# A gated-attention and two-layer expert kernel: token groups of 512, weights stationary in both down projections, layers written out

## The chip, the cores and the metric

The kernel runs on one core of a Trainium2 chip. The metric is the device time of one execution in microseconds (us). The core has TensorE (PE, matrix products; its weight loads are shown as PEld), VectorE (DVE), ScalarE (ACT), GpSimd (POOL) and SyncE (SP), which here issues the DMAs. Each engine runs its own list of instructions in order and waits for the others on counting semaphores.

## The reference

All data is float32. An attention with a decayed state gives 3072 tokens of 384 channels; two feed-forward layers with different activations follow.

```
# B=4 batches, H=8 heads, S=768 steps, D=48
f = 1/(1+exp(-f_logit))
for t in range(S):
    state = f[t][:,None]*state + outer(k[t], v[t])     # 48x48 per head
    y[t]  = q[t] @ state
x = y as [B*S=3072, H*D=384]
h = x @ moe_w_in          # 384 -> 2048
x = (max(h,0) + log1p(exp(-|h|))) @ moe_w_out          # 2048 -> 384
h = x @ moe2_w_in
g = h if h>=1, 0 if h<=-1, else (h+1)**2/4
out = g @ moe2_w_out      # [3072, 384]
```

## The kernel before, in words

**Products.** Every product of the two feed-forward layers is made three times: each operand is kept as a coarse part (`hi`, float32r) and the rest (`lo`, float32r), and `three` (L415 to L418) adds hi·hi, hi·lo and lo·hi in one PSUM bank.

**Groups.** The 3072 tokens are cut into 8 groups of `GT` = 384 in each layer. A layer's inner width 2048 is cut into `FT` = 16 slices t. For a group and a slice, `up` (L420) makes `h_ps[t % 2]` (128 inner channels x 384 tokens) with 9 matmuls; ScalarE and VectorE make the activation from it (`activate`, `log`, `gated`), store its two parts (`split_hi` L599, `split_lo` L742), and `down` (L434) takes them with 9 matmuls into three PSUM banks `y_ps`. In layer 0 `down` keeps the weights stationary and the tokens move; in layer 1 the activations are stationary and the 384 output channels of `w_out` move, so that the output comes out token by token.

**Order.** PE's list for a group is a row of slots 2 to 17 (`SLOTS`): in slot s it holds `up(s)`, `down(s-2)`, then attention work. The last two slots of a group already hold `up` 0 and 1 of the next. ScalarE and VectorE have lists with the same slots (bodies at L663 and L850): VectorE's slot s is `gated(s-1)`, attention work, `split_lo(s-1)`. There are two `h_ps`, two `gate`, `g_hi`, `g_lo` buffers; `up(t+2)` waits for `gated(t)`, `down(t)` for `split_lo(t)`. At the end of a group `copy_y` (L601 on ScalarE, L745 on VectorE) empties `y_ps` into `y_sb`, and SP stores it; only then may the next group's `down(0)` run.

**Attention.** It is done in 24 units of 128 tokens, three to a group, while the feed-forward part of the group before runs. `ahead` (L184) puts a unit's steps in slots: `PREP` gives four preparing steps, `MAIN` = (3, 7, 11) the slot in which its first of five main steps stands. VectorE's share is in `prep` (L750: step 1 is one addition L756 and four scans L761; step 3 is L771, L773 and L776) and `main` (L779: step 1 masks the scores, step 2 updates the state, step 4 is the split of x, L812). GpSimd multiplies by the results (L387, L390). The first group's units are done in a prologue with an order of its own (`first_group`, L204), together with splitting the first layer's weights.

**Loops.** `groups` (L158) runs groups 0 to 5 of each layer in a hardware loop of three rounds of two groups, on every engine, with waits on values that are worked out from the loop's register; groups 6 and 7 are written out. A second run of both layers follows under a condition (`once_more`, L168) that isn't met here.

**Between the layers.** Layer 0 stores each group of y to `x_mid` in DRAM (layout group, partition, then 3 x 384), layer 1 loads it back and splits it (`split_x_in`). The second layer's weights are loaded and split in layer 0's last group.

Of the kernel before, what the change touches and what calls it, by code (L numbers as in the profile page):

```python
# [1 line left out]

# [24 lines left out]
CHUNKS = S // P  # L27
# [7 lines left out]
ACT = mybir.ActivationFunctionType  # L35


def build(nc, qkf, v, w, out, x_mid):


    with ExitStack() as ctx:
# [13 lines left out]
        x_hi = sb("x_hi", [P, 2, KT, GT], F32R)  # L55
        x_lo = sb("x_lo", [P, 2, KT, GT], F32R)
        x_in = sb("x_in", [P, KT, GT])
        y_sb = sb("y_sb", [P, KT, GT])
        soft = sb("soft", [P, 2, GT])
        gate = sb("gate", [P, 2, GT])  # L60
        g_hi = sb("g_hi", [P, 2, GT], F32R)
        g_lo = sb("g_lo", [P, 2, GT], F32R)

        qkf_sb = sb("qkf_sb", [P, UNITS, 3, PAIRS, P])
        v_sb = sb("v_sb", [P, UNITS, DM])
        dec = sb("dec", [P, PAIRS, P])
        inv = sb("inv", [P, UNITS, PAIRS, P])
# [26 lines left out]
        unit_in = [sem(f"unit_in{j}") for j in range(UNITS)]  # L94
# [73 lines left out]
        def once_more(eng, general, prologue, body):  # L168
            eng.wait_ge(flagged, 1)
            flag = eng.value_load(too_much[0:1, 0:1], min_val=0, max_val=1)  # L170
            with eng.If(flag != 0):
                general()
                prologue()
                groups(eng, (2, 3), body)

        def count(layer):

            return FT * GROUPS * ((layer + 1) // 2)

        def from_memory(layer, last):  # L180

            return layer % 2 == 0 if last else layer >= 1

        def ahead(layer, g, half, last, slot, prep, main):  # L184

            if layer == 0 and not last:
                for j in range(UNITS):
                    if 0 <= slot - MAIN[j] < STAGES:
                        main(g + 1, 1 - half, j, slot - MAIN[j])
                for slots, j, n in PREP:  # L190
                    if slot in slots and not (n == 2 and isinstance(g, int)):
                        prep(g + n, j, slots.index(slot))

        def nothing(*_):
            pass

        def banks(u):


            if isinstance(u, int) and u == 1:  # L200
                return h_ps[0], h_ps[1], y_ps[0]
            return a_ps, b_ps, c_ps

        def first_group(prep, main, split_w):  # L204


            for s in range(3):
                prep(0, 0, s)
            prep(0, 1, 0)
            prep(0, 0, 3)  # L210
            prep(0, 1, 1)
            main(0, 0, 0, 0)
            prep(0, 1, 2)
            prep(0, 2, 0)
            main(0, 0, 0, 1)
            prep(0, 1, 3)
            prep(0, 2, 1)
            split_w(0)
            split_w(1)
            main(0, 0, 1, 0)  # L220
            prep(0, 2, 2)
            main(0, 0, 0, 2)
            prep(0, 2, 3)
            main(0, 0, 1, 1)
            split_w(2)
            split_w(3)
            main(0, 0, 0, 3)
            main(0, 0, 0, 4)
            main(0, 0, 2, 0)
            split_w(4)  # L230
            main(0, 0, 1, 2)
            split_w(5)
            main(0, 0, 2, 1)
            split_w(6)
            split_w(7)
            split_w(8)
            main(0, 0, 1, 3)
            main(0, 0, 1, 4)
            split_w(9)
            split_w(10)  # L240
            prep(1, 0, 0)
            main(0, 0, 2, 2)
            main(0, 0, 2, 3)
            main(0, 0, 2, 4)
            prep(1, 0, 1)
            split_w(11)
            split_w(12)
            prep(1, 0, 2)

        def rest_of_first(prep, split_w):  # L250

            prep(1, 0, 3)
            for m in range(13, FT):
                split_w(m)
# [14 lines left out]
        def _(sp):  # L269
            def load_unit(g, j):  # L270
                u = UNITS * g + j
                for half in range(2):
                    sp.dma_start(qkf_sb[64 * half:64 * half + D, j].rearrange("p a b t -> p (a b t)"),
                                 qkf[bass.ds(2 * u + half, 1)].rearrange("a d n -> (a d) n")
                                 ).then_inc(unit_in[j], 16)
                sp.dma_start(v_sb[:, j, :], v[bass.ds(u, 1)].rearrange("a t n -> (a t) n")).then_inc(unit_in[j], 16)
# [6 lines left out]
            def load_x(g):  # L283
                sp.dma_start(x_in[:].rearrange("p k t -> p (k t)"),
                             x_mid[bass.ds(g, 1)].rearrange("a p n -> (a p) n")).then_inc(x_in_s, 16)

            def prologue():
                sp.sem_inc(y_sb_free, 16)
                sp.sem_inc(y_ps_free, KT)
                for j in range(UNITS):  # L290
                    sp.wait_ge(qk_padded, j + 1)
                    sp.wait_ge(f_padded, j + 1)
                    load_unit(0, j)
# [3 lines left out]
                load_unit(1, 0)  # L297
                for m in range(RAW, FT):
                    if m in (12, 15):
                        j = 1 if m == 12 else 2  # L300
                        sp.wait_ge(ya_done, j + 1)
                        load_unit(1, j)
                    load_w(m)

            def body(layer, g, half, last):
                G = GROUPS * layer + g
                if layer == 0 and not isinstance(g, int):

                    for j in range(UNITS):
                        sp.wait_ge(ya_done, UNITS * (g + 1) + j + 1)  # L310
                        load_unit(g + 2, j)
                if from_memory(layer, last):
                    ahead_of = g + 1 if not last else 0
                    before = GROUPS * (layer if last else layer - 1)
                    sp.wait_ge(y_sb_free, 16 * (before + ahead_of + 2))
                    sp.wait_ge(xlo_done, UNITS * (G + 1))
                    load_x(ahead_of)
                if layer % 2 == 0 and isinstance(g, int):
                    start = FT * (layer + 1)
                    for m in range(start + RAW, start + FT) if last else range(start, start + RAW):  # L320
                        load_w(m)
                sp.wait_ge(y_ps_free, KT * (G + 2))
                y = y_sb[:].rearrange("p k t -> p (k t)")
                if layer % 2 == 0:
                    sp.dma_start(x_mid[bass.ds(g, 1)].rearrange("a p n -> (a p) n"), y).then_inc(y_sb_free, 16)
# [3 lines left out]
                if layer == 3 and last:  # L329
                    sp.wait_ge(y_sb_free, 16 * (4 * GROUPS + 1))  # L330

            def general():
                per_batch = 16 * (1 + PAIRS * 2 * CHUNKS)
                sp.wait_ge(gen_ready, 1)
                with sp.Fori(0, B) as b:
# [9 lines left out]
                    for half in range(2):  # L345
                        sp.wait_ge(gen_x, 2 * b + half + 1)
                        sp.dma_start(x_mid[bass.ds(2 * b + half, 1)].rearrange("a p n -> (a p) n"),
                                     y_sb[:].rearrange("p k t -> p (k t)")).then_inc(gen_stored, 16)
                sp.wait_ge(gen_stored, 16 * (GROUPS + 1))

            def again():
                load_x(0)
# [8 lines left out]
            groups(sp, (0, 1), body)  # L361
            sp.wait_ge(y_sb_free, 16 * (2 * GROUPS + 1))
# [4 lines left out]
        def _(pool):  # L367
            for j in range(UNITS):
# [13 lines left out]
            def prep(g, j, s):  # L382
                u = UNITS * g + j
# [7 lines left out]

            def split_w(m):
# [5 lines left out]
            def prologue():  # L398
                first_group(prep, nothing, split_w)
                rest_of_first(prep, split_w)  # L400

            def body(layer, g, half, last):
                for slot in SLOTS:
                    ahead(layer, g, half, last, slot, prep, nothing)
                if layer == 0 and last:
                    split_w(2 * FT - 2)
                    split_w(2 * FT - 1)

            prologue()
            groups(pool, (0,), body)  # L410


        @block.tensor
        def _(pe):
# [4 lines left out]

            def up(layer, G, t, par):  # L420

                slice_split(pe, FT * layer + t)
                if t == 0:
                    pe.wait_ge(xlo_done, UNITS * (G + 1))
                n = FT * G + t
                if not (isinstance(n, int) and n < 2):
# [533 lines left out]
```

## Time and profile before

| what | value |
|---|---|
| runs shown | 984.26, 984.65 and 2411.18 us; median 984.65 |
| profiled execution, span from its first to its last instruction | 980.0 us |
| around that span, against the median | 4.6 us |
| PE busy | 950.8 us, 97% of the span |
| DVE, ACT, POOL busy | 552.1, 477.0, 87.6 us |
| mean granted TensorE clock | 0.985 |
| DMA | 46.62 MB, mean 48 GB/s |

The span is what the sums are made against. [...]

### The profile page before, as it was taken

To read this page: it belongs to the slowest core of one execution; us is meant where nothing else is said; L and a number is where in the kernel's file an instruction comes from. 1 tells how busy PE (TensorE), PEld (TensorE's weight loads), DVE (VectorE), ACT (ScalarE), POOL (GpSimd) and SP (SyncE) were. 2 spreads that over 40 slices of the span, in tenths; PEclk is the share of its full clock that TensorE was granted. 3 is DMA by queue.
4 is the path that set the end of the run, shared out by engine and by line. 5 is a ranking of instruction groups with operands and counts; after the bars stand their busy time and mean duration, and the time that the engine had idled before them with its cause. 6 is when DMAs were issued, how large, how long until landed. Compare 5 with 4: busy or idle time off the path is not lost.

```text
span 980.0 us, 16612 instructions
## 1 busy us (share of the span) xinstructions
PE 950.8 (97%) x5912; PEld 933.2 (95%) x5912; DVE 552.1 (56%) x1057; ACT 477.0 (49%) x1001; POOL 87.6 (9%) x71
## 2 busy tenths in 40 slices
PE   6879999999999999999999999999999999999997
PEld 3779999999999999999999999999999999999996
DVE  6875556465556465565644665555555555555553
ACT  3455665565656565656557853333333333333322
POOL 4341102011111011110100010000000000000000
PEclk9599999999999999999999999999999999999999
DMA  8813121211213031212202310101010101010000
GB/s 195 227 29 65 34 58 34 57 36 33 58 40 58 28 66 33 57 33 76 78 2 68 128 65 1 49 2 48 0 48 0 48 0 48 0 49 1 25 1 28
DMA packets 16716, 46.62 MB, mean 48 GB/s; under 512 B 2048, under 2 KB 8192, under 8 KB 16640
## 3 DMA queue, kind: packets, MB, share of 16 engines
q1 hardware_dynamic: 16640, 45.62, 17.8%
q8 instruction: 46, 0.75, 0.3%
q14 instruction: 30, 0.25, 0.1%
HBM read 36.18 MB, written 9.44 MB: 47 GB/s over the span
## 4 chain that ended last, share of the span: by engine, by line
PE 94%; DVE 3%; ACT 1%; issue 1%; DMA 1%; POOL 0%; SPq 0%; DVEq 0%; ACTq 0%; POOLq 0%
PE h_ps L416 14%; PE y_ps L416 13%; PE y_ps L418 13%; PE y_ps L417 13%; PE h_ps L417 13%; PE h_ps L418 13%; PE a_ps L503 4%; PE a_ps L482 2%; PE a_ps L499 2%; PE c_ps L489 1%; PE c_ps L471 1%; PE b_ps L509 1%; DVE dec L761 1%; DVE g_lo L742 1%; DMA v_sb<-v 1%
## 5 line engine op out<-in xcount | busy, mean ns | idle before, releaser
L742 DVE TENSOR_TENSOR g_lo<-gate,g_hi 128x384 fp32r<-128x384 f32 x256 | 162.2, 634 | 344.9 <-ACT g_hi L599 344.9
L416 PE MATMUL h_ps<-x_hi,w_hi 128*128 128x384 f32 x768 | 263.6, 343 | 4.0 <-DVE gate L726 2.6
L417 PE MATMUL h_ps<-x_lo,w_hi 128*128 128x384 f32 x768 | 257.2, 335 | 0.0
L418 PE MATMUL h_ps<-x_hi,w_lo 128*128 128x384 f32 x768 | 257.1, 335 | 0.0
L587 ACT ACTIVATE soft<-h_ps 128x384 f32<-128x384 f32 x128 | 63.0, 492 | 258.6 <-PE h_ps L418 258.5
L416 PEld LDWEIGHTS h_ps<-x_hi,w_hi 128*128 128x128 f32 x768 | 144.5, 188 | 9.0 <-DVE gate L726 3.5
L417 PEld LDWEIGHTS h_ps<-x_lo,w_hi 128*128 128x128 f32 x768 | 144.5, 188 | 0.0
L418 PEld LDWEIGHTS h_ps<-x_hi,w_lo 128*128 128x128 f32 x768 | 144.3, 188 | 0.0
L583 ACT ACTIVATE soft<-h_ps 128x384 f32<-128x384 f32 x128 | 63.0, 492 | 148.7 <-PE h_ps L418 148.5
L599 ACT ACTIVATE g_hi<-gate 128x384 fp32r<-128x384 f32 x256 | 131.8, 515 | 5.8 <-DVE gate L726 3.9
L416 PE MATMUL y_ps<-g_hi,w_hi 128*128 128x384 f32 x384 | 129.0, 336 | 4.8 <-DVE g_lo L742 4.8
L418 PE MATMUL y_ps<-g_hi,w_lo 128*128 128x384 f32 x384 | 129.1, 336 | 0.0
L416 PE MATMUL y_ps<-w_hi,g_hi 128*128 128x384 f32 x384 | 128.5, 335 | 0.4 <-DVE g_lo L742 0.3
L417 PE MATMUL y_ps<-g_lo,w_hi 128*128 128x384 f32 x384 | 128.8, 335 | 0.0
L418 PE MATMUL y_ps<-w_hi,g_lo 128*128 128x384 f32 x384 | 128.3, 334 | 0.0
L417 PE MATMUL y_ps<-w_lo,g_hi 128*128 128x384 f32 x384 | 128.3, 334 | 0.0
L416 PEld LDWEIGHTS y_ps<-g_hi,w_hi 128*128 128x128 f32 x384 | 72.5, 189 | 5.1 <-DVE g_lo L742 5.1
L734 DVE SCALAR_TENSOR_TENSOR gate<-soft,h_ps 128x384 f32<-128x384 f32 x128 | 70.9, 554 | 4.4
L416 PEld LDWEIGHTS y_ps<-w_hi,g_hi 128*128 128x128 f32 x384 | 72.1, 188 | 1.0 <-DVE g_lo L742 1.0
L418 PEld LDWEIGHTS y_ps<-g_hi,w_lo 128*128 128x128 f32 x384 | 72.5, 189 | 0.0
L417 PEld LDWEIGHTS y_ps<-g_lo,w_hi 128*128 128x128 f32 x384 | 72.5, 189 | 0.0
L418 PEld LDWEIGHTS y_ps<-w_hi,g_lo 128*128 128x128 f32 x384 | 72.1, 188 | 0.0
(84 smaller groups left out, 1168.7 us busy)
## 6 DMA issues: line engine op xcount, KB each, us to landing
qkf_sb<-qkf SPq DMA_DIRECT2D x48, 288.0 KB, 4.7
w_raw<-w SPq DMA_DIRECT2D x32, 384.0 KB, 4.6
v_sb<-v SPq DMA_DIRECT2D x24, 192.0 KB, 4.8
x_mid<-y_sb SPq DMA_DIRECT2D x8, 576.0 KB, 3.2
x_in<-x_mid SPq DMA_DIRECT2D x8, 576.0 KB, 4.1
out<-y_sb SPq DMA_DIRECT2D x8, 576.0 KB, 3.3
```

Source lines behind the costliest of these rows:

```text
L416: nc.tensor.matmul(out_ap, hi1, hi2, start=start, stop=False, skip_group_check=True)
L417: nc.tensor.matmul(out_ap, hi1, lo2, start=False, stop=False, skip_group_check=True)
L418: return nc.tensor.matmul(out_ap, lo1, hi2, start=False, stop=stop, skip_group_check=True)
L471: mm = nc.tensor.transpose(c_ps[:, p * ROWS:(p + 1) * ROWS], k[0:ROWS, p, :], ident[0:ROWS, 0:ROWS])
L482: mm = nc.tensor.matmul(bank[:, p * P:(p + 1) * P], k[a:a + D, p, :], q[a:a + D, p, :], start=True, stop=True, skip_group_check=True)
L499: nc.tensor.matmul(a_ps[:, c], q[0:ROWS, p, :], state[0:ROWS, p, :], start=(p == 0), stop=False, skip_group_check=True)
L503: mm = nc.tensor.matmul(a_ps[:, c], scores[:, a, p, :], v_sb[:, j, c], start=False, stop=True, skip_group_check=True)
L583: nc.scalar.activation(s, h, ACT.Abs).then_inc(abs_done, 1)
L587: nc.scalar.activation(s, h, ACT.Relu, bias=1.0).then_inc(abs_done, 1)
L599: nc.scalar.activation(g_hi[:, t % 2, :], gate[:, t % 2, :], ACT.Copy).then_inc(ghi_done, 1)
L734: nc.vector.scalar_tensor_tensor(out=g, in0=s, scalar=0.25, in1=h, op0=ALU.mult, op1=ALU.max).then_inc(g_done, 1)
L742: nc.vector.tensor_tensor(g_lo[:, t % 2, :], gate[:, t % 2, :], g_hi[:, t % 2, :].bitcast(F32), ALU.subtract).then_inc(glo_done, 1)
```

## The change

The groups of a layer get sizes of their own, written as numbers of 128-token units: 3, 2, 3, 4, 4, 4, 4 in layer 0 (seven groups, 384, 256, 384 and four times 512 tokens) and six times 4 in the others. Matmuls, activations, splits and copies have the group's width. Layer 1's `down` has the form of layer 0's: weights stationary, tokens moving; its output has channels on partitions, is stored to `out` of shape (384, 3072), and the host turns it. `x_mid` is one array (partition, 3, 3072). All loops over groups are gone: each engine's list is written out, all waits are on constants. The attention units keep a ring of three buffers, but their slots come from `MAIN[count]`, by the size of the group that they are for, and `PREP` is a distance to that slot; step 4 of VectorE's share of a unit (the split of x) moves to step 3. The prologue's order is unchanged.

```diff
-GT = 3 * P
-UNITS = GT // P
-GROUPS = B * S // GT
-PREP = (((2, 3, 4, 6), 1, 1), ((6, 7, 8, 10), 2, 1), ((10, 11, 12, 14), 0, 2))
-MAIN = (3, 7, 11)
+UNITS = B * CHUNKS
+RING = 3
+SIZES = ((3, 2, 3, 4, 4, 4, 4), (4, 4, 4, 4, 4, 4), (4, 4, 4, 4, 4, 4), (4, 4, 4, 4, 4, 4))
+NMAX = 4 * P
+MAIN = {2: (4, 9), 3: (3, 7, 11), 4: (2, 5, 9, 12)}
+PREP = (-5, -4, -3, -1)
...
+def make_slots():
+    out = {}
+    for g in LAYER0[1:]:
+        for j in range(g.count):
+            out[g.unit + j] = FT * (g.index - 1) + MAIN[g.count][j]
+    return out
+def main_at(g, slot):
+    at = FT * g.index + slot
+    return [(u, at - m) for u, m in MAIN_SLOT.items() if 0 <= at - m < STAGES] if g.layer == 0 else []
+def prep_at(g, slot):
+    at = FT * g.index + slot
+    if g.layer:
+        return []
+    first = LAYER0[1].unit
+    return [(u, PREP.index(at - m)) for u, m in MAIN_SLOT.items() if u > first and at - m in PREP]
...
-        def groups(eng, layers, body):
-            for layer in layers:
-                with eng.Fori(0, GROUPS // 2 - 1) as i:
-                    for half in range(2):
-                        body(layer, 2 * i + half, half, False)
-                body(layer, GROUPS - 2, 0, False)
-                body(layer, GROUPS - 1, 1, True)
...
                 for k in range(KT):
                     c = slice(k * P, (k + 1) * P)
-                    mm = three(h_ps[t % 2][:, 0:GT], w_hi[:, t, c], w_lo[:, t, c],
-                               x_hi[:, par, k, :], x_lo[:, par, k, :], k == 0, k == KT - 1)
+                    mm = three(h_ps[t % 2][:, 0:g.n], w_hi[:, t, c], w_lo[:, t, c],
+                               x_hi[:, g.par, k, 0:g.n], x_lo[:, g.par, k, 0:g.n], k == 0, k == KT - 1)
...
-                    if layer % 2 == 0:
-                        mm = three(y_ps[k][:, 0:GT], w_hi[:, t, cw], w_lo[:, t, cw],
-                                   g_hi[:, t % 2, :], g_lo[:, t % 2, :], t == 0, t == FT - 1)
-                    else:
-                        mm = three(y_ps[k][:, 0:DM], g_hi[:, t % 2, c], g_lo[:, t % 2, c],
-                                   w_hi[:, t, DM:2 * DM], w_lo[:, t, DM:2 * DM], t == 0, t == FT - 1)
+                    mm = three(y_ps[k][:, 0:g.n], w_hi[:, t, cw], w_lo[:, t, cw],
+                               g_hi[:, t % 2, 0:g.n], g_lo[:, t % 2, 0:g.n], t == 0, t == FT - 1)
...
-                    sp.dma_start(out[bass.ds(g * GT, GT), :].rearrange("(t p) m -> p t m", p=P),
-                                 y_sb[:]).then_inc(y_sb_free, 16)
+                    sp.dma_start(out.rearrange("(k p) t -> p k t", p=P)[:, :, g.token:g.token + g.n],
+                                 y_sb[:, :, 0:g.n]).then_inc(y_sb_free, 16)
...
-            groups(pe, (0, 1), body)
+            for g in FIRST_RUN:
+                body(g)
...
-                if s == 4:
-                    split_x(g, half, j, b_ps)
+                if s == 3:
+                    split_x(u, b_ps)
...
             def body(g):
+                nxt = next_group(g)
                 for slot in SLOTS:
+                    of, t = (g, slot - 1) if slot <= FT else (nxt, slot - FT - 1)
+                    gated(of, t)
+                    for u, s in main_at(g, slot):
+                        main(u, s)
+                    for u, s in prep_at(g, slot):
+                        prep(u, s)
+                    split_lo(of, t)
...
+                copy_y(g)
```

## Rows read from the trace of the kernel before

**Rows 1.** The profile's page, busy time by engine and the span in 40 slices.
```profile
PE 950.8 (97%) x5912; PEld 933.2 (95%) x5912; DVE 552.1 (56%) x1057; ACT 477.0 (49%) x1001; POOL 87.6 (9%) x71
...
PE   6879999999999999999999999999999999999997
...
PEclk9599999999999999999999999999999999999999
```

**Rows 2.** The page's chain that ended last, its shares by engine.
```profile
PE 94%; DVE 3%; ACT 1%; issue 1%; DMA 1%; POOL 0%; SPq 0%; DVEq 0%; ACTq 0%; POOLq 0%
```

**Rows 3.** Busy time in windows; columns: window, length, PE, PEld, DVE, ACT, POOL, clock, DMA.
```profile
328.00:500.00 172.00, 172.00 (x1174) 169.31 (x1175) 97.22 (x199) 102.77 (x216) 21.58 (x16) 1.00 0.21 53
...
560.00:960.00 400.00, 400.00 (x2309) 400.00 (x2309) 220.24 (x415) 140.24 (x308) 3.84 (x2) 1.00 0.07 25
```

**Rows 4.** Timeline of PE at half clock; columns: start us, us, instruction.
```profile
63.67 0.52 PE L417 MATMUL y_ps<-g_lo,w_hi 128*128 128x384 f32 x1
...
65.91 0.52 PE L418 MATMUL y_ps<-g_hi,w_lo 128*128 128x384 f32 x1
```

**Rows 5.** Timeline at full clock, a wide matmul followed by transposes.
```profile
77.53 0.34 PE L418 MATMUL y_ps<-g_hi,w_lo 128*128 128x384 f32 x1
77.53 0.42 PEld L509 LDWEIGHTS b_ps<-ident,y_att 128*128 128x128 f32 x3
77.71 0.49 PE L509 MATMUL b_ps<-ident,y_att 128*128 128x128 f32 x3
```

**Rows 6.** Two lines' matmuls: length of a record in ns, least, median and most.
```profile
L509 PE MATMUL b_ps<-ident,y_att x69: 271/272/473, 24.7 to 513.4; 128*128 128x128 f32 x69
...
L418 PE MATMUL y_ps<-w_hi,g_lo x384: 333/334/346, 578.4 to 973.5; 128*128 128x384 f32 x192
```

**Rows 7.** Timeline of PE at the two ends of a round of layer 0's loop.
```profile
192.12 0.34 PE L418 MATMUL y_ps<-g_hi,w_lo 128*128 128x384 f32 x1
193.94 0.44 PE L416 MATMUL h_ps<-x_hi,w_hi 128*128 128x384 f32 x1 [1.49 <-DVE gate L726]
...
326.14 0.34 PE L418 MATMUL y_ps<-g_hi,w_lo 128*128 128x384 f32 x1
327.87 0.44 PE L416 MATMUL h_ps<-x_hi,w_hi 128*128 128x384 f32 x1 [1.39 <-issue]
```

**Rows 8.** Groups of instructions: count, busy us, mean ns of one, idle before.
```profile
L599 ACT ACTIVATE g_hi<-gate 128x384 fp32r<-128x384 f32 x256 | 131.8, 515 | 5.8 <-DVE gate L726 3.9 <-DVE gate L734 1.7
...
L726 DVE SCALAR_TENSOR_TENSOR gate<-h_ps,soft 128x384 f32<-128x384 f32 x128 | 70.3, 550 | 0.9 <-DVE g_lo L742 0.3
...
L761 DVE TENSOR_TENSOR_SCAN dec<-inv,cap 112x128 f32<-112x128 f32 x96 | 34.8, 424 | 1.1
...
L773 DVE SCALAR_TENSOR_TENSOR dec<-dec,inv 112x512 f32<-112x512 f32 x24 | 16.6, 692 | 0.8
...
L620 ACT ACTIVATE inv<-qkf_sb 112x512 f32<-112x512 f32 x24 | 14.8, 617 | 6.5 <-DMA v_sb<-v 6.5
...
L812 DVE TENSOR_TENSOR x_lo<-b_ps,x_hi 128x384 fp32r<-128x384 f32 x23 | 12.5, 542 | 0.5 <-ACT x_hi L645 0.5
...
L756 DVE TENSOR_SCALAR inv<-inv 112x512 f32<-112x512 f32 x24 | 9.9, 413 | 6.3 <-ACT inv L620 6.3
...
L771 DVE TENSOR_TENSOR worst<-worst,dec 112x4 f32<-112x4 f32 x24 | 3.7, 156 | 1.5 <-POOL qkf_sb L387 1.5
```

**Rows 9.** The kernel's end, timeline.
```profile
973.86 0.87 ACT L605 ACTIVATE y_sb<-y_ps 128x384 f32<-128x384 f32 x2 [2.52 <-PE y_ps L418]
...
974.76 0.40 SPq L327 DMA_DIRECT2D out<-y_sb  x1
```

**Rows 10.** Window 975 to 977 us: no engine busy, then clock, DMA share, GB/s.
```profile
975.00:977.00 2.00, 0.00 (x0) 0.00 (x0) 0.00 (x0) 0.00 (x0) 0.00 (x0) 1.00 0.67 238
```

**Rows 11.** Four scans in a row, from the chain in order of time.
```profile
14.15 2.32 DVE dec L761 x4
...
48.38 1.38 DVE dec L761 x4
```

More of the change, by code:

```diff
@@ L172, in once_more @@
                 general()
[L173 to L192, printed above, removed]
@@ L194, in nothing, with next_group, same_banks_before @@
-        def nothing(*_):
-            pass
+                prologue(SECOND_RUN[0])
+                for g in SECOND_RUN:
+                    body(g)
+        def next_group(g):
+            return None if g.layer % 2 == 1 and g.last else GROUPS[g.G + 1]
         def banks(u):
-            if isinstance(u, int) and u == 1:
-                return h_ps[0], h_ps[1], y_ps[0]
-            return a_ps, b_ps, c_ps
+            return (h_ps[0], h_ps[1], y_ps[0]) if u == 1 else (a_ps, b_ps, c_ps)
+        def same_banks_before(u):
+            return 0 if u == 2 else u - 1
@@ L396, in split_w @@
                                             ALU.subtract).then_inc(w_done_pool, 1)
[L398 to L402, printed above, removed]
+            first_group(prep, main, split_w)
+            rest_of_first(prep, split_w)
+            for g in LAYER0:
                 for slot in SLOTS:
[L404 to L410, printed above, removed]
+                    for u, s in prep_at(g, slot):
+                        prep(u, s)
+            split_w(2 * FT - 2)
+            split_w(2 * FT - 1)
         @block.tensor
@@ L457, in keep_warm, with main @@
                                      start=True, stop=True, skip_group_check=True)
-            def main(g, half, j, s):
-                u = UNITS * g + j
-                first = isinstance(u, int) and u == 0
-                before = 1 if isinstance(u, int) and u == 2 else u
+            def main(u, s):
+                j = u % RING
+                first = u == 0
+                before = same_banks_before(u)
                 a_ps, b_ps, c_ps = banks(u)
@@ new lines, in split_x, with split_x_in @@
+            def split_x(u, b_ps):
+                g = [g for g in LAYER0 if g.unit <= u][-1]
+                act.wait_ge(xt_done, u + 1)
+                if g.G >= 2:
+                    act.wait_ge(h_done, FT * (g.G - 1))
+                c = slice((u - g.unit) * P, (u - g.unit + 1) * P)
+                nc.scalar.activation(x_hi[:, g.par, :, c],
+                                     b_ps[:, 0:DM].rearrange("p (k t) -> p k t", k=KT), ACT.Copy).then_inc(xhi_done, 1)
+            def split_x_in(g, k):
+                act.wait_ge(x_in_s, 16 * (g.G - len(LAYER0) + 1 - sum(h.layer == 2 and h.index == 0 and 0 for h in GROUPS)))
+                act.wait_ge(h_done, FT * (g.G - 1))
+                nc.scalar.activation(x_hi[:, g.par, k, 0:g.n], x_in[:, k, 0:g.n], ACT.Copy).then_inc(xhi_done, 1)
@@ L675, in body @@
+            def body(g):
+                nxt = next_group(g)
+                for slot in SLOTS:
+                    of, t = (g, slot) if slot < FT else (nxt, slot - FT)
+                    for u, s in main_at(g, slot):
+                        main(u, s)
+                    if g.layer % 2 == 0 and g.last and slot >= 3:
+                        split_w(FT * (g.layer + 1) + slot - 3)
+                    if of:
+                        activate(of, t)
                     if t >= 1:
-                        split_hi(Gn, t - 1)
+                        split_hi(of or g, t - 1) if of else None
@@ L677, in body @@
                     else:
-                        split_hi(G, FT - 1)
-                    if lay % 2 == 0 and more:
-                        log(lay, Gn, t)
-                    ahead(layer, g, half, last, slot, prep, nothing)
-                    if from_memory(layer, last) and slot in (6, 8, 10):
-                        loads = (GROUPS * layer if last else GROUPS * (layer - 1) + g + 1) + 1
-                        split_x_in(G + 1, 1 - half, (slot - 6) // 2, loads)
-                    if layer % 2 == 1 and last and slot == FT:
+                        split_hi(g, FT - 1)
@@ L686, in body @@
+                    if of and of.soft:
+                        log(of, t)
+                    for u, s in prep_at(g, slot):
+                        prep(u, s)
+                    if nxt and nxt.layer > 0 and slot in (6, 8, 10):
+                        split_x_in(nxt, (slot - 6) // 2)
+                    if not nxt and slot == FT:
                         break
-                copy_y(G)
-                if layer % 2 == 0 and last:
-                    split_w(FT * (layer + 2) - 1)
+                copy_y(g)
@@ L691, in general @@
+                if g.layer % 2 == 0 and g.last:
+                    split_w(FT * (g.layer + 2) - 1)
             def general():
@@ L863, in body @@
                         find_flag(slot)
[L864 to L866 removed]
+                    if g.layer % 2 == 0 and g.last and slot >= 3:
+                        split_w(FT * (g.layer + 1) + slot - 3)
+                    if not nxt and slot == FT:
                         break
[L868 to L870 removed]
+                copy_y(g)
```

546 lines of the change are left out of this document (284 added, 262 removed).

## The prediction, made before the changed kernel was run

> **What bounds the kernel now.** The page comes first: PE is busy 97% of the span, in nearly every one of its 40 slices, at nine tenths or more of the full clock from the third slice on; DVE has 56%, ACT less [rows 1]. The chain that ended last says the same in another way: 94% of it is PE [rows 2]. A busy PE may still be full of small waits, so the windows are next: in 400 us of layer 1 PE is busy for all 400.00 us with 2309 matmuls, and in a long stretch of layer 0, with attention work between, for 172.00 of 172.00 [rows 3]. So PE's stream of matmuls sets the end, and the other engines matter only if they come to stop it. What counts is the pitch, the time between two matmuls' starts: 400 / 2309 = 173.2 ns for 384 columns. [...]
>
> [...] The change keeps the number of columns (each layer still moves 3072 tokens through 2 x 9 matmuls of 16 slices: 4608 x 384 columns in both layers together) and cuts the number of matmuls. So its gain is what of the pitch belongs to the matmul and not to its columns. Three forms fit a pitch of 173.3 at 384:
> - a fixed addition: columns / 2.4 + 13.3, which gives 226.7 at 512 and 120.0 at 256;
> [...]
> - a rate: 0.451 ns a column, 231.1 at 512 and 115.6 at 256.
>
> [...] But where transposes follow a wide matmul, their first starts 0.18 us behind it, no sooner than another wide one would, though three such weight loads with their waits fit in 0.42 us [rows 5]. [...] Between addition and rate no row decides, since all wide matmuls have 384 columns. [...]
>
> [...]
>
> **The sum on PE.** Before: 4608 x 173.3 ns = 798.7 us. After: a group of 16 slices has 16 x 18 = 288 matmuls. Ten groups of 512 (four in layer 0, six in layer 1), 2880 x 226.7 = 652.8; two of 384, 576 x 173.3 = 99.8; one of 256, 288 x 120.0 = 34.6. Together 787.2, so **-11.5 us**. By the rate 798.7, nothing; by the floor 619.2 + 99.8 + 49.9 = 768.9, -29.8. That layer 1's `down` turns its operands round costs nothing of itself: both forms are loads of 128 columns and moves of 384 before. The attention's matmuls (24 units) and the prologue are unchanged.
>
> **Loops.** PE stands still at the two ends of a round in layer 0's loop: 193.94 - 192.12 and 327.87 - 326.14, less a pitch each, are 1.65 + 1.56 = 3.2 us [rows 7]. The trace names a gate once and issue once; a wait that comes at both loop ends and nowhere else in layer 0 is the loop's. Written out, they go: **-3.2 us**. Layer 1's loop shows none (400.00 of 400.00 [rows 3]), so no more. Ends: 0, if something else is late there, and -3.2.
>
> **Wider steps on ACT and DVE.** Exp, log, copies and gates at 512 take what the 512-wide ones take now: ACT 617 in place of 515, DVE 692 in place of 550 [rows 8]. A slot of PE grows from 18 x 173 = 3.12 to 4.08 us, so four ACT steps (2.5) and three DVE steps a slot leave more room than before. Average load is no danger.
>
> **Attention steps in fewer slots.** This is what can cost. Four units now share 16 slots, and VectorE's list puts into slots 1 and 8 both step 3 of one unit and step 1 of the next. Step 3 is 156 + 2 x 692 = 1.54 us, step 1 is 413 + 4 x 345 = 1.8 (four scans in 1.38 [rows 11]; 424 is the mean [rows 8]); in slot 8 the split of x, 0.54, stands ahead: 3.9 us, with hand-overs 4.2. Behind them in VectorE's list waits `split_lo` of the slice, and PE's `down` of the next slot waits for that. At 512: `gated(7)` ends about 3.3 us behind the end of `up(7)`; with a slot of 4.08 and 0.36 for a unit's transposes that is 1.1 before the end of `up(8)`. So 4.2 of attention steps end 3.1 behind it, `split_lo` (about 0.77) 3.9, and it is wanted at 4.08: just hidden. In the slot at a group's boundary `copy_y` (0.69) comes on top: 0.1 to 0.2 late. At 384 the same slot is 3.12: group 2, which hosts the first four-unit group, is late by about 1 us in slot 8, by about 2 at its beginning (its `gated(0)` ends as `up(1)` does; 3.5 + 0.6 + 0.45 behind it, against 2.6) and 0.9 at its end. The group of 256 has slots of 2.16 us and hosts three units: some 1 us more. Sum: 2 + 1 + 0.9 + 0.3 + 1 = 5.2, **+5 us**. Ends: 0, if PE's queue has more slack than this, and 15 (below).
>
> **The end.** The last store is a third larger: 768 KB at 238 GB/s [rows 10] instead of 576, +0.8; the two copies before it [rows 9] +0.2. **+1 us**. Pieces of 2 KB for the DMA, in place of 4.6 KB for `x_mid` and 1.5 KB for `out`, lie beside 170 us and more of matmuls and cost nothing; nor do waits on constants, which leave register work out.
>
> **Sum.** 980.0 - 11.5 - 3.2 + 5 + 1 = 971.3 us of span; with the 4.6 around it **975.9 us**, 0.9% less. The measurement tells about 2% from no change.
>
> **The rivals.**
> - *Rate* (0.22): 980.0 - 0 - 3.2 + 5 + 1 + 4.6 = 987.4. [...]
> - *Floor* (0.12): no wait in the group of 256, since its slots stay long: 980.0 - 29.8 - 3.2 + 4 + 1 + 4.6 = 956.6. [...]
> - *VectorE's bunched slots* (0.16), the one that ends slower than before. Place: slots 1 and 8 of layer 0's groups 1 to 5. Price: four scans have taken 2.32 us where others took 1.38 [rows 11]; were it so beside GpSimd's products each time, 0.9 us come on top in each of eleven slots without slack, 5 + 10 = 15 us of waits: 980.0 - 11.5 - 3.2 + 15 + 1 + 4.6 = 985.9. It decides from 13.7 us of waits on, where all the gain is gone. Against it: 96 scans average 424, near the short form.
> - My forecast holds 0.50.
>
> **How the numbers follow.** Forecast 0.50, rate 0.22, bunched slots 0.16, floor 0.12. Faster by over 2% is below 965: the floor's share and a little of the forecast with no waits at all, 0.13. Slower by over 2% is above 1004.3: rate and bunched slots together, or a wait that I don't see, 0.06. Within 2%: 0.81. The range from 964 to 989 takes in forecast and rate with waits of 0 to 8 us, the most of the bunched slots, and leaves the floor out.
>
> **What would show it.** The pitch of the 512-column matmuls in layer 1's windows is the main thing: 226.7 for the forecast, 231.1 for the rate, 215 for the floor. The 256-column group gives the same answer from the other side: 120, 115.6 or 173. At group ends in layer 0 no gap of 1.6 us without a named releaser. PE's waits for `g_lo` in layer 0 sum to about 5 us, most of them in groups 1 and 2. The prediction is wrong if layer 1's pitch is below 220, or if waits in layer 0 exceed 12 us.

## The result, and the profile after

The changed kernel takes 979.69 us (median of 6 runs, 978.99 to 982.19) against 984.71 us for the kernel before beside it: ratio 0.996, 95% interval 0.9947 to 0.9973. One of the six executions before, of 2411.18 us, stands apart from the rest. The forecast was 975.9, 0.9% less than before; the ratio gives 0.4% (0.3 to 0.5): inside the range and on the right side, but less than half the size. The span of the profiled execution went from 980.0 to 977.9 us, where the sum had 971.3.

The page of the changed kernel, busy time, two lines of the 40 slices and the chain's shares, which answer to [rows 1] and [rows 2]:

```profile
PE 942.7 (96%) x5048; PEld 808.1 (83%) x5048; DVE 542.0 (55%) x920; ACT 456.4 (47%) x861; POOL 89.8 (9%) x71
...
PE   5879999999999999999999999999999999999996
...
PEclk9599999999999999999999999999999999999999
...
PE 88%; DVE 5%; ACT 3%; issue 2%; DMA 1%; POOL 0%; SPq 0%; DVEq 0%; ACTq 0%; POOLq 0%
```

864 matmuls are gone (5048 in place of 5912), weight loads fell from 95 to 83% of the span, and PE's own busy time by 8 us. But the chain, 94% PE before, is 88% PE now: DVE's share of it rose from 3 to 5% and ACT's from 1 to 3%. That is the first sign of waits that were not there.

**The pitch.** A window of layer 1, as in [rows 3], and the timeline of PE where the first 256-column matmuls run, with a wait behind them (slot 16 of group 0, whose own `down` still has 384 columns):

```profile
600.00:900.00 300.00, 300.00 (x1325) 248.43 (x1324) 156.70 (x239) 94.85 (x171) 0.00 (x0) 1.00 0.07 22
```

```profile
115.79 0.28 PE L465 MATMUL h_ps<-x_hi,w_hi 128*128 128x256 f32 x1
115.91 0.28 PE L466 MATMUL h_ps<-x_lo,w_hi 128*128 128x256 f32 x1
116.03 0.28 PE L467 MATMUL h_ps<-x_hi,w_lo 128*128 128x256 f32 x1
116.75 0.44 PE L465 MATMUL y_ps<-g_hi,w_hi 128*128 128x384 f32 x1 [0.45 <-DVE g_lo L784]
117.03 0.34 PE L466 MATMUL y_ps<-g_lo,w_hi 128*128 128x384 f32 x1
```

300 us / 1325 = 226.4 ns at 512 columns, and PE is never idle there; 0.12 us at 256. Each 128 columns more, from 256 to 384 and from 384 to 512, add 53.2 ns, 2.41 columns a ns. The addition of 13.3 ns holds at both ends, the rate (231.1 and 115.6) and the floor, a pitch set by the load of the next weights (215 and 173), do not. So the first term of the sum, -11.5 us, is as forecast (7.7 of it were to come in layer 1: the last 2304 wide matmuls before take 400.3 us, the last 1728 of the changed kernel 392.5).

**The waits.** The largest, in the same view, at the beginning of group 2, behind VectorE's slot 8 of that group, at its end, and at a boundary of two groups of 512:

```profile
174.56 0.34 PE L467 MATMUL h_ps<-x_hi,w_lo 128*128 128x384 f32 x1
177.29 0.41 PE L465 MATMUL y_ps<-g_hi,w_hi 128*128 128x384 f32 x1 [2.39 <-DVE y_sb L790]
...
210.10 0.34 PE L467 MATMUL h_ps<-x_hi,w_lo 128*128 128x384 f32 x1
212.00 0.44 PE L465 MATMUL y_ps<-g_hi,w_hi 128*128 128x384 f32 x1 [1.56 <-DVE g_lo L784]
...
251.88 0.40 PE L467 MATMUL h_ps<-x_hi,w_lo 128*128 128x512 f32 x1
253.44 0.47 PE L465 MATMUL y_ps<-g_hi,w_hi 128*128 128x512 f32 x1 [1.16 <-DVE y_sb L790]
...
341.56 0.39 PE L467 MATMUL h_ps<-x_hi,w_lo 128*128 128x512 f32 x1
342.53 0.47 PE L465 MATMUL y_ps<-g_hi,w_hi 128*128 128x512 f32 x1 [0.58 <-DVE y_sb L790]
```

The time between the two starts, less a pitch, is 2.55, 1.72, 1.33 and 0.74 us. From 66 us on there are ten such places over 0.25 us in layer 0: these four, two of 0.60 among slots of 256-column matmuls (slot 16 of group 0, slot 15 of group 1), one more of 0.74, and three of 0.31 behind slot 8 of the groups of 512. Together 9.2 us, against the forecast's 5.2. What VectorE does ahead of the wait at 212.00, with GpSimd's list of the same time:

```profile
206.70 0.56 DVE L855 TENSOR_TENSOR x_lo<-b_ps,x_hi 128x384 fp32r<-128x384 f32 x1 [0.17 <-ACT x_hi L691]
207.18 0.15 DVE L813 TENSOR_TENSOR worst<-worst,dec 112x4 f32<-112x4 f32 x1
207.37 0.69 DVE L815 SCALAR_TENSOR_TENSOR dec<-dec,inv 112x512 f32<-112x512 f32 x1
208.09 0.69 DVE L818 SCALAR_TENSOR_TENSOR inv<-dec,inv 112x512 f32<-112x512 f32 x1
208.70 0.42 DVE L798 TENSOR_SCALAR inv<-inv 112x512 f32<-112x512 f32 x1
209.15 2.34 DVE L803 TENSOR_TENSOR_SCAN dec<-inv,cap 112x128 f32<-112x128 f32 x4
211.42 0.53 DVE L784 TENSOR_TENSOR g_lo<-gate,g_hi 128x384 fp32r<-128x384 f32 x1
```

```profile
208.86 1.40 POOL L441 TENSOR_TENSOR qkf_sb<-qkf_sb,inv 112x512 f32<-112x512 f32 x1 [13.18 <-DVE inv L818]
```

The slot is the one that the forecast drew: split of x, step 3, step 1, and only then `g_lo`, for which PE waits. But the four scans last 2.34 us, not 1.38 as in the short row of [rows 11]. GpSimd's product of q is released by step 3 and runs from 208.86 to 210.26. One by one in the trace, the first scan, begun at 209.15, lasts 1.39 us and ends 0.28 us behind the product; the other three have 0.39 each, as always. In the groups' view the scans' sum went up:

```profile
L803 DVE TENSOR_TENSOR_SCAN dec<-inv,cap 112x128 f32<-112x128 f32 x96 | 42.6, 504 | 0.8
```

From 34.8 us [rows 8] to 42.6: 7.8 us, eight times the 0.97 or so by which one set of scans grew. There are eight slots that hold step 3 ahead of step 1 (slots 1 and 8 for each of the four groups of four units), and just those eight sets are long in the trace, all others of layer 0 last 1.37.

The profile before has the same sign, in the prologue. The set of scans at 14.15 us that took 2.32 [rows 11] began 0.29 us behind a product of q:

```profile
13.86 1.38 POOL L390 TENSOR_TENSOR qkf_sb<-qkf_sb,inv 112x512 f32<-112x512 f32 x1 [1.80 <-DVE inv L776]
```

One more set there, at 20.26 us, is the same; the other 22 of the kernel before have no product beside them and last 1.37.

**The end and the loops.** The last copies and the last store, which answer to [rows 9]:

```profile
970.76 1.09 ACT L649 ACTIVATE y_sb<-y_ps 128x512 f32<-128x512 f32 x2 [3.17 <-PE y_ps L467]
```

```profile
971.88 0.38 SPq L376 DMA_DIRECT2D out<-y_sb  x1
```

From the store's issue to the end of the span are 6.0 us (5.3 before), the copies 1.09 (0.87): +1.0 in all, as forecast. The two stops of 1.6 us at the loop's ends [rows 7] are gone.

**The balance of the two profiles.** Matmuls -11.5, loops -3.2, ten waits +9.2, start +0.3, end +1.0 make -4.2; the spans differ by -2.1. The +2.1 in between is found by this subtraction; 0.8 of it are restarts. A restart is seen in the rows above: behind the wait at 116.75 the second matmul starts 0.28 us after the first instead of 0.17. The ten of them cost 0.08 to 0.11 us each, 1.0 in all, against 0.2 behind the two loop stops before. For the other 1.3 us no single place is shown.

The medians differ by 5.0 us, the spans by 2.1. Most of that is in which execution was profiled. In 59 later executions of the kernel before, the time stood 2.0 to 2.2 us above the span, so its median of 984.7 goes with a span of about 982.5: the profiled 980.0 was a short one, and the 4.6 us "around the span" are 2.2. For the changed kernel 1.7 lie around the span in each of the six executions, and the profiled one is near the median. That is 2.5 + 0.4 us, the 2.9 between the two differences. What made that one execution short stays open.

### The profile page after: what moved, and what is told of

The parts are those of the page before. It is cut to its first block, busy times and chain, and to the rows that moved or that the text cites. A ratio compares the mean times of both kernels' runs of the same rounds, so it can differ in the third digit from the quotient of the medians.

```text
span 977.9 us, 13426 instructions
## 1 busy us (share of the span) xinstructions
PE 942.7 (96%) x5048; PEld 808.1 (83%) x5048; DVE 542.0 (55%) x920; ACT 456.4 (47%) x861; POOL 89.8 (9%) x71
## 4 chain that ended last, share of the span: by engine, by line
PE 88%; DVE 5%; ACT 3%; issue 2%; DMA 1%; POOL 0%; SPq 0%; DVEq 0%; ACTq 0%; POOLq 0%
PE h_ps L465 13%; PE y_ps L465 13%; PE y_ps L467 13%; PE y_ps L466 12%; PE h_ps L467 12%; PE h_ps L466 12%; PE a_ps L544 4%; PE a_ps L523 2%; PE a_ps L540 2%; DVE dec L803 2%; PE c_ps L530 1%; DVE g_lo L784 1%; PE c_ps L512 1%; PE b_ps L550 1%; ACT soft L627 1%
## 5 line engine op out<-in xcount | busy, mean ns | idle before, releaser
L784 DVE TENSOR_TENSOR g_lo<-gate,g_hi 128x512 fp32r<-128x512 f32 (+2 forms) x208 | 149.2, 717 | 342.2 <-ACT g_hi L643 342.2
L465 PE MATMUL y_ps<-g_hi,w_hi 128*128 128x512 f32 (+2 forms) x624 | 234.7, 376 | 12.7 <-DVE g_lo L784 8.0
L465 PE MATMUL h_ps<-x_hi,w_hi 128*128 128x512 f32 (+2 forms) x624 | 239.6, 384 | 1.2 <-DVE gate L768 1.2
L467 PE MATMUL y_ps<-g_hi,w_lo 128*128 128x512 f32 (+2 forms) x624 | 233.2, 374 | 0.0
L466 PE MATMUL y_ps<-g_lo,w_hi 128*128 128x512 f32 (+2 forms) x624 | 233.1, 374 | 0.0
L466 PE MATMUL h_ps<-x_lo,w_hi 128*128 128x512 f32 (+2 forms) x624 | 233.1, 374 | 0.0
L467 PE MATMUL h_ps<-x_hi,w_lo 128*128 128x512 f32 (+2 forms) x624 | 232.9, 373 | 0.0
L643 ACT ACTIVATE g_hi<-gate 128x512 fp32r<-128x512 f32 (+2 forms) x208 | 122.1, 587 | 9.1 <-DVE gate L768 7.0
L768 DVE SCALAR_TENSOR_TENSOR gate<-h_ps,soft 128x512 f32<-128x512 f32 (+2 forms) x112 | 68.4, 611 | 0.9 <-issue 0.2
L629 ACT ACTIVATE soft<-soft 128x512 f32<-128x512 f32 (+2 forms) x112 | 64.0, 571 | 3.6
L636 ACT ACTIVATE soft<-soft 128x512 f32<-128x512 f32 (+2 forms) x112 | 62.1, 554 | 0.0
L441 POOL TENSOR_TENSOR qkf_sb<-qkf_sb,inv 112x512 f32<-112x512 f32 x24 | 33.1, 1378 | 255.1 <-DVE inv L818 255.1
```

The source lines that it names most:

```text
L465: nc.tensor.matmul(out_ap, hi1, hi2, start=start, stop=False, skip_group_check=True)
L466: nc.tensor.matmul(out_ap, hi1, lo2, start=False, stop=False, skip_group_check=True)
L467: return nc.tensor.matmul(out_ap, lo1, hi2, start=False, stop=stop, skip_group_check=True)
L629: nc.scalar.activation(s, s, ACT.Exp, scale=-1.0).then_inc(exp_done, 1)
L636: nc.scalar.activation(s, s, ACT.Ln, bias=1.0).then_inc(soft_done, 1)
L643: nc.scalar.activation(g_hi[:, t % 2, 0:g.n], gate[:, t % 2, 0:g.n], ACT.Copy).then_inc(ghi_done, 1)
```

## The experiments

In every run the start varies by some us (the first wide matmul between 43.9 and 48.7 us), so beside the ratio stands the stretch W from the first wide matmul's start to the last one's, by the timeline of PE: 925.3 us for the kernel before, 921.9 for the changed one. W is from one execution, and its first 20 us hold a stretch at the half clock (granted 0.50) that is not the same in every run (3.4 us from 63.0 on in the kernel before, 6.8 us from 60.3 on in e5), so differences of about 1 us in W carry no weight. Each ratio stands against the kernel before on the same chip; e1 to e4 ran on one chip, e5 to e8 on a second, e9 and e10 on a third, so medians of different chips compare through their ratios only. e4 and e10 leave most of q and k unscaled: their result is not the reference's, and they serve only to measure time.

| run | what | median us | ratio, interval | W |
|---|---|---|---|---|
| before | | 984.71 | 1 | 925.3 |
| changed | | 979.69 | 0.996 (0.9947 to 0.9973) | 921.9 |
| e1 | all groups 384, written out | 986.02 | 1.0037 (1.0023 to 1.0051) | 928.6 |
| e2 | layer 0 384, layer 1 512 | 979.94 | 0.9966 (0.9953 to 0.9979) | 922.9 |
| e3 | changed, step 3 a slot earlier | 973.37 | 0.9913 (0.9894 to 0.9932) | 915.0 |
| e4 | changed, GpSimd's products short | 970.41 | 0.9882 (0.9862 to 0.9902) | 915.5 |
| e5 | e1, split of x a step later | 982.65 | 0.9998 (0.9984 to 1.0011) | 926.1 |
| e6 | layer 0 as 3,3,3,3,4,4,4 | 977.91 | 0.9953 (0.9938 to 0.9967) | 920.5 |
| e7 | e6 and e3 | 971.84 | 0.9888 (0.9869 to 0.9908) | 914.1 |
| e8 | before, layer 1's down turned | 982.18 | 0.9995 (0.998 to 1.0009) | 926.6 |
| e9 | changed, layer 1 with groups of 384 and 128 | 996.27, one execution | none | 941.5 |
| e10 | e3 and e4 | 967.36 | 0.9821 (0.9786 to 0.9856) | 912.8 |

### e1: all groups of 384, written out

```diff
-SIZES = ((3, 2, 3, 4, 4, 4, 4), (4, 4, 4, 4, 4, 4), (4, 4, 4, 4, 4, 4), (4, 4, 4, 4, 4, 4))
+SIZES = ((3,) * 8, (3,) * 8, (3,) * 8, (3,) * 8)
```

> All four layers in eight groups of three units (384 tokens), the rest as in the changed kernel: loops gone, output transposed, weights stationary in both down projections. My theory: matmuls are as many as before (4608 x 173.3 ns), so only the loop-end waits go: 3.2 us less than before, no wait of PE for g_lo or y_sb over 0.25 us in layer 0 between 70 and 500 us, ratio to before 0.997. Rival (the written-out lists gain or lose something else, for instance instruction supply or register waits): the ratio lies off 0.997 by over 0.002, or the time outside the span changes by itself.

A miss: 1.0037, slower than before, W 3.3 us longer though the loops' stops are gone. Something in the changed lists costs 6.5 us without any larger group. The timeline of PE shows it at most units:

```profile
81.09 0.34 PE L467 MATMUL h_ps<-x_hi,w_lo 128*128 128x384 f32 x1
81.36 0.45 PE L465 MATMUL y_ps<-g_hi,w_hi 128*128 128x384 f32 x1
81.64 0.34 PE L466 MATMUL y_ps<-g_lo,w_hi 128*128 128x384 f32 x1
```

0.27 and 0.28 us in place of twice 0.17: too short to be listed as a wait. There are 19 such places, 0.1 us each with a restart of 0.1 behind it, and six waits of 0.31 us: with the restarts 6.4 us. VectorE's and GpSimd's lists there:

```profile
77.44 0.55 DVE L855 TENSOR_TENSOR x_lo<-b_ps,x_hi 128x384 fp32r<-128x384 f32 x1
77.91 0.15 DVE L813 TENSOR_TENSOR worst<-worst,dec 112x4 f32<-112x4 f32 x1
78.10 0.69 DVE L815 SCALAR_TENSOR_TENSOR dec<-dec,inv 112x512 f32<-112x512 f32 x1
78.82 0.69 DVE L818 SCALAR_TENSOR_TENSOR inv<-dec,inv 112x512 f32<-112x512 f32 x1
79.84 1.46 DVE L784 TENSOR_TENSOR g_lo<-gate,g_hi 128x384 fp32r<-128x384 f32 x1 [0.33 <-ACT g_hi L643]
```

```profile
79.59 1.30 POOL L441 TENSOR_TENSOR qkf_sb<-qkf_sb,inv 112x512 f32<-112x512 f32 x1 [14.11 <-DVE inv L818]
```

The edit that looked free in the change, the split of x at step 3 instead of 4, stands ahead of the next unit's step 3; `g_lo` now begins just behind the start of GpSimd's product and lasts 1.46 us, where it has 0.56 with no product beside it and had 1.00 at this place before the change (81.30 us).

### e5: e1 with VectorE's split of x a step later

```diff
-                if s == 3:
+                if s == 4:
                     split_x(u, b_ps)
```

> e1 (all groups of 384, written out) with VectorE's split of x back at step 4. In e1 PE waits for g_lo about once a unit: 0.1 to 0.3 us, and the first matmul behind each wait is another 0.11 late, 6.5 us in all. Theory C (the split of x, 0.55 us, now stands in the slot of the next unit's preparing step 3, so that g_lo comes to lie wholly beside GpSimd's product of q and lasts 1.46 us in place of 1.00): these 6.5 us go, 6 us less than e1, ratio to before 0.997. Rival D (the earlier or later preparing steps of each group's first unit, or the written-out lists, do it): at most the six longer waits at the groups' beginnings change, time within 2 us of e1.

0.9998 against e1's 1.0037, intervals apart: 0.4%, nearly 4 us. W is only 2.5 less, but e5 has more of the half clock in it; from the 201st wide matmul on, which starts at full clock (granted 1.00) at 103.27 and 104.28 us, e1 takes 872.1 us, e5 868.4 and the kernel before 869.2. The short waits are gone (of the 6.4 us of waits and restarts 2.5 are left), and the same place now reads as before the change: `g_lo` begins 0.74 us behind the product's start and is 0.97 us long:

```profile
81.25 0.97 DVE L784 TENSOR_TENSOR g_lo<-gate,g_hi 128x384 fp32r<-128x384 f32 x1 [0.82 <-ACT g_hi L643]
...
82.61 0.54 DVE L855 TENSOR_TENSOR x_lo<-b_ps,x_hi 128x384 fp32r<-128x384 f32 x1
```

What is left are six waits of 0.31 us in slot 3 of groups 1 to 6, each with its restart: those are rival D's share. In the old list a group's first unit was prepared in slots 10, 11, 12 and 14 of the group before; the distances of the new `PREP` move its steps to the boundary, near `copy_y`. That this is the reason is argued, since no run moved back all four. It has some support: e7 differs from e6 by step 3 alone, one slot earlier, and the two waits of 0.31 us that e6 has in slot 3 of its groups 1 and 2 stand there in slot 2, with 0.86 us each and `y_sb` as the releaser. So C has nearly 4 us and 2.5 are left, which is most of what the loops gave (3.2): ratio 0.9998, not 0.997.

### e3: step 3 one slot earlier

```diff
-PREP = (-5, -4, -3, -1)
+PREP = (-5, -4, -3, -2)
```

> The changed kernel with PREP = (-5, -4, -3, -2): preparing step 3 of a unit one slot earlier, so that it no longer shares slot 8 and slot 1 with step 1 of the next unit. Theory A (VectorE's bunched steps delay split_lo and copy_y): of the 9.3 us of PE's waits over 0.25 us in layer 0 at most 4 are left, 5 to 6 us less time than the changed kernel, ratio to before about 0.990. Theory B (VectorE's operations are longer beside GpSimd's products, wherever they stand): waits of about the same sum, in other slots, time within 2 us of the changed kernel.

As theory A has it: ratio 0.9913 where the changed kernel has 0.996, the intervals apart, W 6.9 us less, and the waits over 0.25 us fall from 9.2 to 2.4 us. The scans' row is back where it was before the change, although GpSimd multiplies as long as ever (L441, 32.1 us): step 1 no longer follows step 3 in a slot, so the scans no longer meet the product.

```profile
L803 DVE TENSOR_TENSOR_SCAN dec<-inv,cap 112x128 f32<-112x128 f32 x96 | 34.8, 425 | 0.8
...
L441 POOL TENSOR_TENSOR qkf_sb<-qkf_sb,inv 112x512 f32<-112x512 f32 x24 | 32.1, 1336 | 167.0 <-DVE inv L818 167.0
```

### e4: GpSimd's products short

```diff
-                    pool.tensor_tensor(k, k, dec[0:ROWS], ALU.mult).then_inc(k_done, 1)
+                    pool.tensor_tensor(k[:, :, 0:8], k[:, :, 0:8], dec[0:ROWS, :, 0:8], ALU.mult).then_inc(k_done, 1)
...
-                    pool.tensor_tensor(q, q, inv[0:ROWS, j], ALU.mult).then_inc(q_done, 1)
+                    pool.tensor_tensor(q[:, :, 0:8], q[:, :, 0:8], inv[0:ROWS, j, :, 0:8], ALU.mult).then_inc(q_done, 1)
```

> The changed kernel with GpSimd's two products per unit cut to 8 of 128 columns each (the rest of q and k stays unscaled): no instruction is gone, but GpSimd is busy for a short time only. Theory A (the placing of VectorE's steps): waits stay at 9 us, the time stays within 1.5 us of the changed kernel. Theory B (contention with GpSimd): scans go back from 504 to 345 to 400 ns and g_lo at 384 from 791 to 560, the waits fall by 4 us and more, and so does the time.

Theory B holds as well: W is 6.4 us less than the changed kernel's, nearly the gain of e3, and the prologue is shorter by 4.5 besides (first wide matmul at 43.90 us, not 48.45). With the placing untouched and GpSimd's product at 0.34 us, the scans lose all that they had too much (every set lasts 1.37 us) and `g_lo` at 384 columns a part (670 ns in place of 791, where 560 was expected). Four waits over 0.25 us are left, 3.3 us in all: that much hangs on the placing with hardly any product beside it. Both of GpSimd's products were cut, so this run doesn't tell q's from k's.

```profile
L803 DVE TENSOR_TENSOR_SCAN dec<-inv,cap 112x128 f32<-112x128 f32 x96 | 32.9, 405 | 0.8
...
L784 DVE TENSOR_TENSOR g_lo<-gate,g_hi 128x384 fp32r<-128x384 f32 x32 | 21.4, 670 | 43.0 <-ACT g_hi L643 43.0
...
L441 POOL TENSOR_TENSOR qkf_sb<-qkf_sb,inv 112x32 f32<-112x32 f32 x24 | 8.2, 342 | 285.4 <-DVE inv L818 285.4
```

### e10: both

> e3 and e4 together: step 3 one slot earlier and GpSimd's products short (q and k mostly unscaled). Theory: both edits take away the same waits, scans and g_lo that lie behind GpSimd's product in a full slot, so the gains don't add: waits of PE in layer 0 near 1 us, and against e4 some 2 us less; of e4's gain about 4 us lie in the prologue, where the products are short too. If they were two separate causes the gains would add, and this would take 6 us less than e4.

W is 2.7 us less than with e4 alone, not 6, and two waits over 0.25 us are left, 0.9 us. The gains don't add: most of the loss is one wait with two conditions, a slot with two units' steps in it and GpSimd's product running beside the second. Taking either away takes most of it.

### e2: layer 1 alone at 512

```diff
-SIZES = ((3, 2, 3, 4, 4, 4, 4), (4, 4, 4, 4, 4, 4), (4, 4, 4, 4, 4, 4), (4, 4, 4, 4, 4, 4))
+SIZES = ((3,) * 8, (4,) * 6, (4,) * 6, (4,) * 6)
```

> Layer 0 in eight groups of 384, layer 1 in six of 512. My theory: beside e1 layer 1 has 1728 matmuls of 226.7 ns in place of 2304 of 173.3, 391.7 against 399.4 us, so 7.7 us less than e1, and 1 us more for the larger last store: 6.7 us less than e1, some 10 less than before, ratio 0.990; faster than the changed kernel by about 5 us, as layer 0's waits are gone and cost more than its 288 matmuls fewer gain (3.8). Rival (the waits in layer 0 of the changed kernel are not from its unit placement): this one is slower than the changed kernel by 3 to 4 us, since 288 matmuls come back and the waits stay.

Against e1 it is right: 6.1 us less (6.7 expected), so layer 1's share of the gain is real. Against the kernel before and the changed one it is a miss (0.9966, not 0.990; equal to the changed kernel, not 5 us faster), since it carries e1's small waits, which I had not known of: 6.4 us with the restarts, where the changed kernel's ten come to 10.2. So layer 0's wider groups as the change has them are worth nothing beside these groups of 384: what 288 fewer matmuls give (3.8 us), 3.8 us more of waits take.

### e6 and e7: no group of 256

```diff
-SIZES = ((3, 2, 3, 4, 4, 4, 4), (4, 4, 4, 4, 4, 4), (4, 4, 4, 4, 4, 4), (4, 4, 4, 4, 4, 4))
+SIZES = ((3, 3, 3, 3, 4, 4, 4), (4, 4, 4, 4, 4, 4), (4, 4, 4, 4, 4, 4), (4, 4, 4, 4, 4, 4))
```

> The changed kernel with layer 0 in groups of 3, 3, 3, 3, 4, 4, 4 units in place of 3, 2, 3, 4, 4, 4, 4: as many groups and so as many matmuls (2016 in layer 0), but no group of 256, and one group of 384 only that hosts four units. By the addition of 13.3 ns a matmul the columns cost the same. Theory A (bunched steps against short slots): the waits of 0.6 us of the group of 256 and one of the long ones go, some 2 us less than the changed kernel; the small waits once a unit stay. If the waits don't depend on the slot's length, nothing changes.

W falls by 1.4 us; the intervals of e6 and of the changed kernel overlap, so the time alone tells nothing. The waits over 0.25 us come to 6.9 us in place of 9.2. The trace keeps the long ones of the group of 384 that hosts the first four-unit group, now group 3: 1.84, 1.72 and 1.33 us.

> e6 and e3 together: groups of 3, 3, 3, 3, 4, 4, 4 and PREP = (-5, -4, -3, -2). Theory A: hardly a wait of PE is left in layer 0; 1 to 2 us less than e3, ratio to before 0.990. If the waits left in e3 come from elsewhere: same as e3.

With step 3 earlier too, W is 914.1, 0.9 less than e3; again the intervals overlap, so the two are not told apart. Unlike e4 and e10 both compute everything. At 0.9888 of the kernel before, where the changed kernel has 0.996, e7 has the lowest ratio of the full versions of this study.

### e8: only layer 1's down turned

Of the edit, the part in `down`; the store to `out` and the host's turning, as in the change, are left out here.

```diff
-                    if layer % 2 == 0:
-                        mm = three(y_ps[k][:, 0:GT], w_hi[:, t, cw], w_lo[:, t, cw],
-                                   g_hi[:, t % 2, :], g_lo[:, t % 2, :], t == 0, t == FT - 1)
-                    else:
-                        mm = three(y_ps[k][:, 0:DM], g_hi[:, t % 2, c], g_lo[:, t % 2, c],
-                                   w_hi[:, t, DM:2 * DM], w_lo[:, t, DM:2 * DM], t == 0, t == FT - 1)
+                    mm = three(y_ps[k][:, 0:GT], w_hi[:, t, cw], w_lo[:, t, cw],
+                               g_hi[:, t % 2, :], g_lo[:, t % 2, :], t == 0, t == FT - 1)
```

> The kernel before with nothing changed but layer 1's down (weights stationary, tokens moving), the output stored transposed. Both forms have 128 columns to load and 384 to move: pitch 173.3 ns as before, time within 1 us, ratio 1.000. Rival: the loads or the transposed store cost something, ratio off by over 0.002; then a part of the changed kernel's loss lies there.

0.9995 with 1 inside the interval: turning the operands and the store costs nothing that 0.2% would show, as forecast. Its use is that the tokens move, so that 512 of them can.

### e9: a group of 128 columns in layer 1

```diff
-SIZES = ((3, 2, 3, 4, 4, 4, 4), (4, 4, 4, 4, 4, 4), (4, 4, 4, 4, 4, 4), (4, 4, 4, 4, 4, 4))
+SIZES = ((3, 2, 3, 4, 4, 4, 4), (4, 4, 4, 4, 4, 3, 1), (4, 4, 4, 4, 4, 4), (4, 4, 4, 4, 4, 4))
```

> The changed kernel with layer 1 in groups of 4, 4, 4, 4, 4, 3 and 1 units, to read the pitch at 128 columns between matmuls of one up or down (the waits between them are large and don't count). If the 13.3 ns are added at every width: 53.3 + 13.3 = 66.7 ns. If the load of the next 128 weights sets a floor, as the first load after an idle stretch suggests (the next one starts 109 ns behind it): about 109 ns.

```profile
975.72 0.27 PE L465 MATMUL y_ps<-g_hi,w_hi 128*128 128x128 f32 x1
...
976.61 0.27 PE L467 MATMUL y_ps<-g_hi,w_lo 128*128 128x128 f32 x1
```

Eight pitches in 0.89 us, 111 ns each, not 66.7: at 128 columns something else than columns and 13.3 ns sets the pitch. One time was taken, 996.27 us, 16.6 more than the changed kernel's median, on another chip. By the pitches alone it should be just that (a group of 512 is 65.3 us, 384 and 128 are 49.9 + 32.0); W has 19.6 more, so waits come on top.

## Why the prediction was wrong

**Pitch: right.** 226.4, 173.2 and 120 ns, so -11.5 us. The forecast had the numbers, not yet the grounds for them.
- That the pitch is columns / 2.4 and 13.3 ns more was the author's own estimate: before the change all wide matmuls have 384 columns, and no row shows how their pitch at full clock divides. The runs show 53.2 ns for each 128 columns from 256 to 512, so 159.6 for 384, and 13.6 besides, 13.3 to within 0.3.
- No run shows the 215 ns that the floor has at 512 columns, nor a load of weights that takes 173; the measured 226.4 and 120 exclude it.
- At the half clock seven pitches take 65.91 - 63.67 = 2.24 us, 320 ns each [rows 4]: 384 columns at 1.2 a ns, half of the 2.4, and nothing besides. An addition that doubles at the half clock would add 26.7 there, and a rate that halves would give 346. So the row speaks against the rate and against every such addition. The addition was the right choice at full clock; what makes it isn't shown.

**Loops: right**, -3.2 us, both stops gone.

**Layer 1's down, the wider steps, the end: right.** e8 has 0.9995; `g_hi` and `gate` at 512 take 620 and 687 ns (617 and 692 forecast); copies and store cost 1.0 us. (A store lies beside one group of matmuls, 65 us, not 170; it costs nothing all the same, PE being busy for 300.00 of 300.00 us of layer 1.)

**"Attention steps in fewer slots": this step failed.** It had +5 us; the trace has 9.2 in the waits over 0.25 us, 10.2 with their restarts, and 11.3 if all that the balance leaves over is counted. The places were right but for the two of 0.60 us: slots 1 and 8, most of it in group 2. Two things were missing.
- Scans were taken at 1.38 us, the short row. Where step 3 stands right ahead of step 1, GpSimd's product is running, and they last 2.34. The rival of the bunched slots had the mechanism with 0.9 us a slot; I set it at 0.16 because 96 scans averaged 424 ns, which says only that the old list had the two in a row nowhere but twice in the prologue; the row of GpSimd at 13.86 us would have shown what made the 2.32. An average over a placing that the change undoes is no evidence on the new one. The rival's eleven slots are eight, with 7.8 us on VectorE's list, and slack swallowed part of it: with the products short (e4) the waits are 3.3 us in place of 9.2, so about 6 of the 9.2 hang on the product, and what the placing costs by itself is less than the 5 forecast.
- A wait costs the restart too, about 0.1 us for the next matmul, 1.0 us in all.

The split of x at step 3 got no price beyond slot 8's sum. In groups of 384 (e1 against e5) it is nearly 4 us by itself. In the changed kernel it can't be a large part of the miss: the waits for `g_lo` and `y_sb` that the trace names are all ten over 0.25 us, and in the group of 256, where split and step 3 also meet, three gaps of 0.06 to 0.15 us are all that there is. No run moved it there alone.

The scans (inputs `inv` and `cap`) begun at 209.15 beside a product that ends at 210.26 lose 0.96 us, and e4 takes it away by the product's length alone. Priced so at the time, each of the eight slots of VectorE's list would have had some 0.95 us more, ahead of the slack.

**The result's place.** 979.69 lies between the forecast and the bunched slots' 985.9. By the spans of the two profiles the sum was short by 6.6 us, 6.3 of it in the disputed term and 0.3 in the start; by the medians only by 3.8. That the medians came nearer is no merit of the sum: it is the short execution that was profiled before.

## What to carry to other kernels

The matmuls here, 256 to 512 columns wide, pay a constant each, some 13.3 ns of 226.4 at 512, and fewer and wider ones pay it less often; read that constant from the pitches at two widths (173.2 ns at 384, 226.4 at 512), since one width alone can't say what belongs to the matmul. When steps are put into fewer slots, price each step with what the step ahead of it has just released on GpSimd (four scans took 2.34 us beside its product, and 1.37 alone): the average from the old order doesn't hold. An edit that moves one short instruction by a slot "because nothing waits for it" can delay what stands behind it; look at what its neighbour in the list is.

## What the runs showed that was not expected

The pitch of float32r matmuls at full clock is 120, 173.2 and 226.4 ns at 256, 384 and 512 columns, columns / 2.4 + 13.3 to within 0.3 ns, while at half clock 384 columns take exactly 320 [rows 4]; at 128 columns it is 111, no longer 66.7. Behind the changed kernel's wait at 116.75 the second load of weights starts 0.11 us after the first (116.86); the 111 of e9 are near that, so a load may be the floor there, though no run varied the load alone. Where the 13.3 ns come from stays open.

`g_lo` and the scans, begun beside GpSimd's product, aren't slowed in proportion, they end shortly after the product does: the first scan at 209.15 0.28 us behind it, `g_lo` 0.41 us behind it in e1 (79.84 + 1.46 against 79.59 + 1.30) and 0.42 in e5 (81.25 + 0.97 against 80.51 + 1.29), though it lasted half a microsecond less there, while alone `g_lo` takes 0.53 to 0.56. Its own row shows only a longer instruction, and no view names GpSimd as what it waited for.
